# Routing tokens to experts: the choice spread over 128 columns, digits found by turns on the vector engine, the last route without a search

## The chip, the cores and the metric

One Trainium2 chip, one core. The metric is the time of one execution on the device in microseconds (us). Engines: PE (TensorE, matmuls), DVE (VectorE), ACT (ScalarE), POOL (GpSimd), SP (SyncE, which issues most DMAs).

## The reference, cut to what matters

```python
attn_out = _attn_ref(q, k, v)                    # 4 x 8 heads, 576 positions, 64 wide
x = attn_out.transpose(0, 2, 1, 3).reshape(2304, 512)

# _moe_ref: E = 8 experts, cap = 2304 // 8 = 288 tokens each
logits = x @ w_gate
for idx in np.argsort(-logits.flatten()):
    tok, e = int(idx) // E, int(idx) % E
    if assigned[tok] >= 0 or counts[e] >= cap:
        continue
    assigned[tok] = e; counts[e] += 1
for e in range(E):
    mask = assigned == e
    out[mask] = np.maximum(x[mask] @ w1[e], 0) @ w2[e]       # 512 -> 1024 -> 512

# _moe2_ref, on all tokens
h = out @ w_in                                               # 512 -> 2048
return (np.maximum(h, 0) + alpha * np.minimum(h, 0)) @ w_out # 2048 -> 512
```

The greedy assignment in the order of the sorted logits is what the routes below compute without a sort. Every token gets an expert, and every expert exactly 288 tokens.

## The kernel before, in words

The first part of the program is the attention with the gate logits; it ends at about 220 us of the span and is the same in both kernels. Its logits lie in SBUF as 128 partitions x 18 tokens x 8 experts.

**Passes.** The second part goes through the experts in the order in which they become full: eight passes, k = 0 to 7. A pass multiplies the 288 tokens of one expert. Its first half has 8 steps for `x @ w1` and `@ w2` (`pe_first`, `pe_second`, two steps apart), its second half 16 steps for `@ w_in` and `@ w_out` (`pe_third`, `pe_fourth`, two steps apart). Each product of 32-bit numbers is three matmuls in fp32r, of a high and a low part (`three`, L939 to L941): ACT writes the high part (`hid`, `xy`, weights), DVE the low part (raw minus high). The second half works on 256 tokens (384 in passes 3 and 7), the rest is carried over (`LEFT`).

**A route** finds the expert of the next pass and its tokens. Route k + 1 runs inside pass k, cut into pieces that alternate between PE (`pe_route`) and DVE (`dve_route`); only route 0 has no pass beside it. `dve_prepare` (five parts) picks for each free token its best open expert (`choice`, a 0/1 row of 8) and cuts the 32 bits of that logit into six digits of 5, 5, 5, 5, 6 and 6 bits. Then each of the six levels finds, for all experts at once, the digit of the threshold. On DVE, L1172 makes a table of 18 x 32 (or 64) ones and zeros, "this token's place is at least j". On PE, the choice piece (L957) is 18 matmuls, with `choice[:, t, :]` as weights (128 rows x 8 columns) and the table as moving data. They give, on 8 partitions, how many tokens of each expert reach j. DVE compares this with the room of each expert (`cap8`, L1174). One matmul with ones (L960) brings the result to all 128 partitions, and DVE counts the j that any expert reaches (`any_v`, `reach`, L1168), subtracts, scales and adds the next digit (L1169, L1170). After the search come a piece that counts (L962), the selection of the fullest expert (L1185 to L1193, which lets SP load its weights), two pieces that rank tokens (L965), and the ids piece (L968: 18 matmuls, `onehot` as 128-column weights). From it come the ids for the indirect gather of the rows (`gather` on POOL, L1484).

**The order of the work around the change** is written by hand. `PLACES` numbers the gaps between two blocks of matmuls in a pass, two in each step. `ROUTE` lists the pieces and parts with the number of places after each. `dve_parts`, `pe_piece` and `prepare_parts` are filled from it, and `pe_pass` and `dve_pass` issue at each place what is due there. The end of a pass also holds, from the last steps of the second half on: two weight units of the next expert (ACT L1418, DVE L1354), the transposes of the gathered rows (`pe_turn`, L983; the third of them waits for the first low part of x), ACT's and DVE's copies of them (L1425, L1251), and the output rows. An engine takes its instructions strictly in order, so what waits on DVE or ACT holds up all that stands behind it.

In route 0 DVE has, after each of the six tables, the low parts of two resident weight units (`DVE_UNIT`, L1354). They need the high parts of ACT (L1418), and these the raw weights, which SP loads after the attention's last store.

Of the kernel before, what the change touches and what calls it, by code (L numbers as in the profile page):

```python
# [631 lines left out]
def route_consts(nc, sb, T, NT, E, J, SLOTS):  # L632
    f = {}
    f["digit_at"] = sb("digit_at", [T, J], F32)
    f["slot_at"] = sb("slot_at", [T, SLOTS], F32)
# [5 lines left out]
    f["before"] = sb("before", [T, T], BF16)  # L641
    return f
# [35 lines left out]
def early_buffers(sb, T, NT, E, J, LEVELS, JT, RAW, DM, FC2, SLOTS):  # L678
# [21 lines left out]
    cap8 = sb("cap8", [E, 1], F32)  # L700
    cap_d = sb("cap_d", [T, E], F32)
# [21 lines left out]
    onehot = sb("onehot", [T, NT, SLOTS], BF16)  # L723
    id_parts = sb("id_parts", [SLOTS, JT, 2], F32)
# [6 lines left out]
    return (open_l, best, pick, pick_n, choice, free, flip, key, digits_i, digits, place, enough, any_v, reach,  # L731
            over_t, tie, choice2, taken, need, room, cap8, cap_d, penalty, full, fullest, sel, junk, expert_f,
# [4 lines left out]
def experts(nc, logits, w1, w2, w_in, w_out, alpha, x_dram, out, ident, f, early, consts_made, n_consts, TILE, SLOTS, psum, sem, sb, over):  # L737
# [19 lines left out]
    RADIX = [1 << bits for bits in DIGIT_BITS]  # L757
    assert sum(DIGIT_BITS) == 32 and max(RADIX) == J
# [9 lines left out]
    def units_of_step(j):  # L768
# [18 lines left out]
    (open_l, best, pick, pick_n, choice, free, flip, key, digits_i, digits, place, enough, any_v, reach,  # L787
     over_t, tie, choice2, taken, need, room, cap8, cap_d, penalty, full, fullest, sel, junk, expert_f,
# [3 lines left out]
    flat_onehot = onehot[:].rearrange("p t m -> p (t m)")  # L792
    at_least = [flat_onehot[:, 0:NT * j].rearrange("p (t j) -> p t j", t=NT) for j in RADIX]

# [22 lines left out]
    step = sem("route_step")  # L817
    begun = sem("begun")
# [7 lines left out]
    PIECES = 2 * LEVELS + 4  # L826
# [31 lines left out]
    for i in range(1, 2 * LEVELS):  # L858
        ROUTE.append((i, 0, 1 if i % 2 else 2))
    ROUTE += [(2 * LEVELS, 0, 2), (2 * LEVELS + 1, 0, 3), (2 * LEVELS + 1, 1, 2), (2 * LEVELS + 2, 0, 2),  # L860
              (2 * LEVELS + 2, 1, 2), (2 * LEVELS + 2, 2, 1), (2 * LEVELS + 3, 0, 2), (2 * LEVELS + 3, 1, 1),
              (2 * LEVELS + 3, 2, 2), (2 * LEVELS + 3, 3, 2), (PIECES, 0, 1)]
    PREPARE = 5
    ASKS = {i: max(p for q, p, _ in ROUTE if q == i) for i in range(PIECES)}
    ASKS[2 * LEVELS + 2] = 1
    dve_parts, pe_piece, at = {}, {}, 0
    for i, part, length in ROUTE:
        if i > 0:
            dve_parts.setdefault(PLACES[at], []).append((i, part))
        at += length  # L870
        if i < PIECES and part == ASKS[i]:
            pe_piece[PLACES[at]] = i
    assert at <= len(PLACES) - 6 and len(pe_piece) == PIECES
    prepare_parts = {}
    for part in range(PREPARE):
        prepare_parts[PLACES[at]] = part
        at += 1

    DVE_UNIT = {2 * m: (2 * m, 2 * m + 1) for m in range(LEVELS)}
# [70 lines left out]
    def pe_route(e, k, i):  # L950

        e.wait_ge(asked, k * PIECES + i + 1)
        if i < 2 * LEVELS:
            radix = RADIX[i // 2]
# [6 lines left out]
        elif i == 2 * LEVELS:  # L961
# [97 lines left out]

    def pe_pass(e, k, more):  # L1060

        for s in range(FIRST):
            if s < FC:
                pe_first(e, k, s)
            if more and 2 * s in pe_piece:
                pe_route(e, k + 1, pe_piece[2 * s])
# [4 lines left out]
        for s in range(SECOND):  # L1071
# [3 lines left out]
            if more and at in pe_piece:  # L1075
                pe_route(e, k + 1, pe_piece[at])
# [593 lines left out]
```

## Time and profile before

| what | value |
|---|---|
| three runs | 949.95, 966.96, 967.49 us, median 966.96 |
| the profiled execution, its own time | 959.19 us |
| its span on the core | 957.5 us |
| mean granted TensorE clock, of full speed | 0.93 |
| PE busy | 889.8 us (93%) |
| PE weight loads | 792.1 us (83%) |
| DVE busy | 644.9 us (67%) |
| ACT busy | 333.1 us (35%) |
| POOL busy | 143.6 us (15%) |
| the chain that ended last | PE 82%, DVE 6%, SP's queue 5%, the others under 3% each |

Matmuls are pipelined: the duration of one is its latency, and the pace is the distance between the starts of two. Busy time of an engine that nobody waits for costs nothing. A timeline row has the start, the duration, the instruction and, in brackets, the idle time of the engine before it with what ended it. PEclk is the granted clock of TensorE, 1.00 being 2.4 GHz and 0.50 being 1.2 GHz. An instruction with an accumulated output (such as L1168) shows a second short record that reads the accumulator.

### The profile page before, as it was taken

Reading aid. Unit: us, or ns where it says so; the run is one execution under the profiler, and the core shown is the slowest. Engines: PE = TensorE matmul, PEld = TensorE weight load, DVE = VectorE, ACT = ScalarE, POOL = GpSimd, SP = SyncE. Lnnn points to the kernel's source line nnn. Section 1 sums busy time; section 2 is a strip of 40 time slices with the busy share of each in tenths; the row PEclk is TensorE's granted clock in tenths of the full one; section 3 lists DMA queues with packets and bytes.
Section 4 is the critical chain, followed back from the end, with each engine's and each line's share of the span. In section 5 each row is a group of like instructions: output and inputs, shape, how many; then the busy total and the mean of one; then the engine's idle time right before and its main releaser. Section 6 shows DMA issues by size and latency. Waiting matters only on the chain.

```text
span 957.5 us, 19340 instructions
## 1 busy us (share of the span) xinstructions
PE 889.8 (93%) x7228; PEld 792.1 (83%) x7228; DVE 644.9 (67%) x1810; ACT 333.1 (35%) x1050; POOL 143.6 (15%) x182
## 2 busy tenths in 40 slices
PE   7989999982189999999999999999999999999996
PEld 6678787872188889899899989898898998999995
DVE  4365755657868986787777666667767776875432
ACT  4645856763044333224214311331242142133111
POOL 4552634430000020011011001100110110020001
PEclk9567986995579999999999999999999999999998
DMA  7665561115344332213024020212121230231000
GB/s 160 152 146 126 137 153 42 43 31 154 113 124 141 89 116 67 89 42 101 25 79 130 1 89 26 76 47 89 50 89 44 75 112 1 89 100 45 1 1 34
DMA packets 122630, 77.30 MB, mean 81 GB/s; under 512 B 64232, under 2 KB 105192, under 8 KB 122536
## 3 DMA queue, kind: packets, MB, share of 16 engines
q1 hardware_dynamic: 119368, 65.83, 25.0%
q0 software_dynamic: 3168, 10.23, 3.4%
q8 instruction: 58, 0.95, 0.4%
q14 instruction: 36, 0.29, 0.1%
HBM read 66.59 MB, written 9.44 MB: 79 GB/s over the span
## 4 chain that ended last, share of the span: by engine, by line
PE 82%; DVE 6%; SPq 5%; ACT 2%; DMA 2%; issue 2%; POOL 0%; ACTq 0%; POOLq 0%; DVEq 0%
PE banks L939 22%; PE banks L940 19%; PE banks L941 19%; SPq L203 3%; PE banks L957 3%; PE banks L272 2%; PE banks L361 2%; ACT prob L529 2%; SPq L213 2%; PE banks L332 2%; PE banks L948 1%; PE banks L309 1%; PE banks L260 1%; PE banks L373 1%; PE banks L983 1%
## 5 line engine op out<-in xcount | busy, mean ns | idle before, releaser
L1449 ACT CAST hid<-act 128x256 fp32r<-128x256 f32 (+1 forms) x128 | 55.5, 434 | 326.7 <-DVE act L1278 326.7
L939 PE MATMUL banks<-xy,win 128*128 128x256 f32 (+1 forms) x480 | 144.1, 300 | 0.0
L941 PE MATMUL banks<-xy,win 128*128 128x256 f32 (+1 forms) x480 | 142.4, 297 | 0.0
L940 PE MATMUL banks<-xy,win 128*128 128x256 f32 (+1 forms) x480 | 142.2, 296 | 0.0
L1276 DVE TENSOR_SCALAR neg<-banks,alph 128x256 f32<-128x256 f32 (+1 forms) x128 | 66.2, 517 | 93.5 <-PE banks L941 81.3
L939 PE MATMUL banks<-wout,hid 128*128 128x512 f32 x288 | 116.3, 404 | 0.5 <-DVE hid L1284 0.5
L940 PE MATMUL banks<-wout,hid 128*128 128x512 f32 x288 | 113.5, 394 | 0.0
L941 PE MATMUL banks<-wout,hid 128*128 128x512 f32 x288 | 112.9, 392 | 0.0
L1484 POOL DMA_INDIRECT rows<-x_rows,id_new x24 | 23.1, 963 | 513.6 <-DVE id_new L1243 508.7
L939 PEld LDWEIGHTS banks<-xy,win 128*128 128x128 f32 x480 | 91.3, 190 | 4.8
L940 PEld LDWEIGHTS banks<-xy,win 128*128 128x128 f32 x480 | 91.2, 190 | 3.9
L941 PEld LDWEIGHTS banks<-xy,win 128*128 128x128 f32 x480 | 91.2, 190 | 0.0
L529 ACT ACTIVATE prob<-banks,nbias 96x102 f32<-96x102 f32 (+1 forms) x256 | 85.6, 350 | 14.3 <-DVE nbias L446 7.8
L939 PE MATMUL banks<-hid,w2s 128*128 128x288 f32 x256 | 79.9, 312 | 0.0
L940 PE MATMUL banks<-hid,w2s 128*128 128x288 f32 x256 | 75.4, 295 | 0.0
L941 PE MATMUL banks<-hid,w2s 128*128 128x288 f32 x256 | 75.3, 294 | 0.0
L591 POOL TENSOR_TENSOR prob<-prob,inverse 96x408 f32<-96x408 f32 (+1 forms) x80 | 61.0, 783 | 94.2 <-DVE inverse L463 89.5
L939 PE MATMUL banks<-xy,w1s 128*128 128x288 f32 x224 | 69.8, 311 | 0.1
L1354 DVE TENSOR_TENSOR w2s<-raw,w2s 128x512 fp32r<-128x512 f32 x64 | 44.0, 688 | 33.8 <-ACT w2s L1418 33.8
L940 PE MATMUL banks<-xy,w1s 128*128 128x288 f32 x224 | 66.7, 298 | 0.0
L941 PE MATMUL banks<-xy,w1s 128*128 128x288 f32 x224 | 66.5, 297 | 0.0
L941 PEld LDWEIGHTS banks<-wout,hid 128*128 128x128 f32 x288 | 54.1, 188 | 12.0
(203 smaller groups left out, 1908.6 us busy)
## 6 DMA issues: line engine op xcount, KB each, us to landing
raw<-in_moe_w SPq DMA_DIRECT2D x128, 256.0 KB, 3.6
qn<-in_q SPq DMA_DIRECT2D x48, 96.0 KB, 2.5
kn<-in_k SPq DMA_DIRECT2D x48, 96.0 KB, 2.4
vn<-in_v SPq DMA_DIRECT2D x4, 1152.0 KB
x_rows<-xs SPq DMA_DIRECT2D x24, 192.0 KB, 2.4
raw<-in_moe_w_in SPq DMA_DIRECT2D x16, 256.0 KB, 3.3
raw<-in_moe_w_out SPq DMA_DIRECT2D x16, 256.0 KB, 3.3
vw<-in_v SPq DMA_DIRECT2D x16, 204.0 KB
```

The lines of the kernel that those rows point to most:

```text
L203: e.dma_start(dst[:, r, heads], src[b, heads, r * T:(r + 1) * T].rearrange("h p d -> p h d")).then_inc(qk_in[half], 16)
L213: e.dma_start(vw[lo:hi, b % 2, j, :].rearrange("p (h d) -> p h d", h=H), vt[b, s0:s0 + hi - lo]).then_inc(vw_in[b % 2], 16)
L529: last = nc.scalar.activation(prob[0:rows, ring, at * width:(at + 1) * width], pS[u % 2][0:rows, g, n * width:(n + 1) * width], ACT.Exp, b ...
L591: nc.gpsimd.tensor_tensor(p, p, inv.unsqueeze(2).to_broadcast([rows, heads, width]), ALU.mult).then_inc(normed, 1)
L939: nc.tensor.matmul(out_ap, a_hi, b_hi, start=start, stop=False)
L940: nc.tensor.matmul(out_ap, a_lo, b_hi, start=False, stop=False)
L941: return nc.tensor.matmul(out_ap, a_hi, b_lo, start=False, stop=stop)
L957: last = nc.tensor.matmul(pR[0:E, 0:radix], choice[:, t, :], at_least[i // 2][:, t, :], start=(t == 0), stop=(t == NT - 1))
L1276: v.tensor_scalar(neg[:, 0:n], pH[j % 2][:, 0:n], 0.0, alph[:, j:j + 1], ALU.min, ALU.mult).then_inc(neg_made, 1)
L1354: v.tensor_tensor(unit_dst(n, resident, 1), raw[:, raw_slot(k, n)[0], :], unit_dst(n, resident, 0).bitcast(F32), ALU.subtract).then_inc(lo ...
L1449: nc.scalar.copy(hid[:, (FC + j) % 3, 0, 0:CHUNK[k]], act[:, j % 2, 0:CHUNK[k]]).then_inc(h_hi, 1)
L1484: nc.gpsimd.indirect_dma_start(out=rows[0:n, j, :], out_offset=None, in_=x_dram, in_offset=bass.IndirectOffsetOnAxis(ap=id_new[0:n, j:j + ...
```

## The change

1. **The choice over 128 columns.** ACT copies `choice` 16 times side by side into `choice_rows` (`act_spread`, 128 x 2304 in bf16, in the buffer of `onehot`). The choice piece takes it as weights of 128 columns, so partition p of the result holds the counts of expert p mod 8, and every expert is there on all partitions' groups of 32.
2. **Digits by turns.** The ones-matmul is gone. DVE compares and sums in one instruction (`own_reach`), transposes the sums in blocks of 32 x 32 (`reach_row`), takes the maximum (`reach`), and subtracts and adds the next digit in one instruction. Instead of scaling the place at each level, digits and tables are scaled by a power of two beforehand (`UNIT`, `scaled_at`). The room stands per partition (`cap`). A level is one PE piece and one DVE part where it was two of each.
3. **The last route without a search.** For expert 7, which takes all tokens that are left, the search, the count and the first rank are left out (`last_parts`, `last_piece`, `first_piece`), and its prepare parts too.
4. **Places.** The lengths in `ROUTE` change: 4 places for each level where it was 1 and 2, and 2 where it was 3 after the selection. Before: 37 places up to the end of a route, now 40; the prepare parts follow behind. `act_spread` for route k + 2 stands in pass k behind the hid cast of step 14 of the second half (`SPREAD_AFTER`).
5. The tables have their own buffer (`tables`), `digits_i` lies in `open_l`, and `slot_at` is bf16.

```diff
+    UNIT = [1.0]
+    for radix in RADIX[1:]:
+        UNIT.append(UNIT[-1] / radix)
...
-    for i in range(1, 2 * LEVELS):
-        ROUTE.append((i, 0, 1 if i % 2 else 2))
-    ROUTE += [(2 * LEVELS, 0, 2), (2 * LEVELS + 1, 0, 3), (2 * LEVELS + 1, 1, 2), (2 * LEVELS + 2, 0, 2),
...
+    for i in range(1, LEVELS):
+        ROUTE.append((i, 0, 4))
+    ROUTE += [(LEVELS, 0, 2), (LEVELS + 1, 0, 2), (LEVELS + 1, 1, 2), (LEVELS + 2, 0, 2),
...
 def pe_route(e, k, i):
-            if i % 2 == 0:
-                for t in range(NT):
-                    last = nc.tensor.matmul(pR[0:E, 0:radix], choice[:, t, :], at_least[i // 2][:, t, :],
-                                            start=(t == 0), stop=(t == NT - 1))
-            else:
-                last = nc.tensor.matmul(pR[0:T, 0:radix], f["ones"][0:E, :], enough[:, 0:radix], start=True, stop=True)
+        if i < LEVELS:
+            if i == 0:
+                e.wait_ge(choice_spread, k + 1)
+            for t in range(NT):
+                last = nc.tensor.matmul(pR[0:T, 0:RADIX[i]], choice_rows[:, t, :], at_least[i][:, t, :],
+                                        start=(t == 0), stop=(t == NT - 1))
...
 def dve_prepare(e, k, part):
         elif part == 4:
-            do(v.tensor_copy(digits[:], digits_i[:]))
...
-            do(v.tensor_copy(place[:, 0, :], digits[:, 0, :]))
+            for l in range(LEVELS):
+                do(v.tensor_scalar(digits[:, l, :], digits_i[:, l, :], float(RADIX[l]) if l else 0.0, UNIT[l],
+                                   ALU.add, ALU.mult), wait=l == LEVELS - 1)
...
 def dve_route(e, k, i, part=0):
+        def find_reach(l):
+            do(v.tensor_scalar(enough[:, 0:RADIX[l]], pR[0:T, 0:RADIX[l]], cap[:], None, ALU.is_ge, ALU.add,
+                               accum_out=own_reach[:]))
+            do(v.transpose(reach_row[:], own_reach[:].to_broadcast([T, 32])))
+            do(v.tensor_scalar(reach_junk[:], reach_row[:], UNIT[l], None, ALU.mult, ALU.max, accum_out=reach[:]))
...
-                    do(v.tensor_scalar(any_v[:, 0:above], pR[0:T, 0:above], 0.0, None, ALU.is_gt, ALU.add, accum_out=reach[:]))
-                    do(v.tensor_scalar(here, place[:, (l - 1) % 2, :], reach[:], float(radix), ALU.subtract, ALU.mult))
-                    do(v.tensor_tensor(here, here, digits[:, l, :], ALU.add))
...
+                find_reach(i - 1)
+                do(v.scalar_tensor_tensor(here, place_of(i - 1), reach[:], digits[:, i, :], ALU.subtract, ALU.add))
...
+def act_spread(e, k):
+        e.wait_ge(step, k * STEPS + CHOSEN)
+        wait(e, answered, k * PIECES)
+        nc.scalar.copy(choice_rows[:].rearrange("p t (m e) -> p t m e", e=E),
+                       choice[:].unsqueeze(2).to_broadcast([T, NT, T // E, E])).then_inc(choice_spread, 1)
...
 def scalar(e):
+        e.wait_ge(consts_made, n_consts)
+        for l in range(LEVELS):
+            nc.scalar.activation(f["scaled_at"][l][:], f["digit_at"][:, 0:RADIX[l]], ACT.Copy, scale=UNIT[l]
+                                 ).then_inc(digits_scaled, 1)
+        act_spread(e, 0)
         over(e)
         for k, n in FIRST_UNITS[:SOON + AHEAD]:
             act_weights(e, k, n)
+        act_spread(e, 1)
```

`vector` also makes the constant `own_expert` by one more reduction and waits for `digits_scaled` ahead of the first prepare part.

DVE's order in route 0, between two tables, is this before (a table, two weight units, and the level's small steps up to the next table):

```order
L1172 TENSOR_TENSOR onehot<-place,digit_at 128x576
L1354 TENSOR_TENSOR win<-raw,win 128x512
L1354 TENSOR_TENSOR wout<-raw,wout 128x512
L1174 TENSOR_SCALAR enough<-banks,cap8 8x32
L1168 TENSOR_SCALAR any_v,reach<-banks 128x32
L1169 TENSOR_SCALAR place<-place,reach 128x18
L1170 TENSOR_TENSOR place<-place,digits 128x18
```

and this after:

```order
L1207 TENSOR_TENSOR tables<-digits,scaled_at 128x576
L1393 TENSOR_TENSOR win<-raw,win 128x512
L1393 TENSOR_TENSOR wout<-raw,wout 128x512
L1191 TENSOR_SCALAR enough,own_reach<-banks,cap 128x32
L1193 STREAM_TRANSPOSE reach_row<-own_reach 128x32
L1194 TENSOR_SCALAR reach_junk,reach<-reach_row 128x32
L1205 SCALAR_TENSOR_TENSOR place<-digits,reach 128x18
```

Where `enough` was followed by a wait for PE's L960, the four small steps now follow each other on DVE.

DVE's order in steps 14 and 15 of the second half of pass 1 is this before (`neg`, `act`, `hid` are the step's own work, `w1s` a weight unit of the next expert):

```order
L1276 TENSOR_SCALAR neg<-banks,alph 128x256
L1278 SCALAR_TENSOR_TENSOR act<-banks,neg 128x256
L1284 TENSOR_TENSOR hid<-act,hid 128x256
L1354 TENSOR_TENSOR w1s<-raw,w1s 128x512
L1276 TENSOR_SCALAR neg<-banks,alph 128x256
L1278 SCALAR_TENSOR_TENSOR act<-banks,neg 128x256
L1284 TENSOR_TENSOR hid<-act,hid 128x256
L1354 TENSOR_TENSOR w1s<-raw,w1s 128x512
```

and this after, from behind the three first rows of step 14:

```order
L1165 TENSOR_TENSOR pick<-pick,pick_n 128x144
L1166 TENSOR_TENSOR choice<-pick,free 128x144
L1393 TENSOR_TENSOR w1s<-raw,w1s 128x512
L1170 TENSOR_SCALAR flip_bits<-best 128x18
L1171 TENSOR_TENSOR key<-best,flip_bits 128x18
L1173 TENSOR_SCALAR open_l<-key 128x18 x6
L1315 TENSOR_SCALAR neg<-banks,alph 128x256
L1317 SCALAR_TENSOR_TENSOR act<-banks,neg 128x256
L1323 TENSOR_TENSOR hid<-act,hid 128x256
L1178 TENSOR_SCALAR digits<-open_l 128x18 x6
L1393 TENSOR_TENSOR w1s<-raw,w1s 128x512
```

The prepare parts 2, 3 and 4 have moved into these two steps; before, they stood in steps 12 and 13. On ACT the same place reads after the change (casts of `hid` for steps 14 and 15, the spread and a weight unit between them):

```order
L1490 CAST hid<-act 128x256
L1515 COPY onehot<-choice 128x2304
L1459 CAST w1s<-raw 128x512
L1490 CAST hid<-act 128x256
L1473 CAST xy<-xy 128x4x64
```

Without the second row this is ACT's order before.

## Rows read from the trace of the kernel before

**Rows 1.** Busy time by stretch: start:end, length, busy us (count) by engine, PEclk, DMA

```profile
120.00:140.00 20.00, 18.99 (x210) 16.28 (x208) 10.49 (x28) 12.13 (x56) 7.42 (x10) 0.87 0.64 158
140.00:160.00 20.00, 20.00 (x142) 15.62 (x142) 9.41 (x19) 11.70 (x60) 7.51 (x8) 0.53 0.28 65
...
240.00:260.00 20.00, 4.14 (x59) 2.95 (x59) 16.69 (x63) 1.23 (x2) 0.00 (x0) 0.50 0.35 105
...
400.00:500.00 100.00, 100.00 (x773) 90.84 (x772) 75.86 (x236) 25.20 (x56) 6.16 (x6) 1.00 0.22 68
```

**Rows 2.** Timeline of DVE in the first route: start us, us, instruction, [idle before]

```profile
226.63 0.69 DVE L1354 TENSOR_TENSOR win<-raw,win 128x512 fp32r<-128x512 f32 x1 [1.09 <-ACT win L1418]
...
228.23 0.24 DVE L1174 TENSOR_SCALAR enough<-banks,cap 8x32 bf16<-8x32 f32 x1
228.76 0.19 DVE L1168 TENSOR_SCALAR_CACHE_REDUCE any_v<-banks 128x32 f32<-128x32 f32 x1 [0.30 <-PE banks L960]
...
229.48 0.76 DVE L1172 TENSOR_TENSOR onehot<-place,digit_at 128x576 bf16<-128x576 f32 x1
...
231.36 0.23 DVE L1174 TENSOR_SCALAR enough<-banks,cap 8x32 bf16<-8x32 f32 x1
```

**Rows 3.** Timeline of PE around two pieces of a route, in pass 1

```profile
436.74 0.29 PE L941 MATMUL banks<-xy,w1s 128*128 128x288 f32 x1
436.97 0.60 PE L957 MATMUL banks<-onehot,choice 128*8 128x32 bf16 x18
...
437.74 0.30 PE L940 MATMUL banks<-xy,w1s 128*128 128x288 f32 x1
437.87 0.29 PE L941 MATMUL banks<-xy,w1s 128*128 128x288 f32 x1
...
439.06 0.29 PE L941 MATMUL banks<-xy,w1s 128*128 128x288 f32 x1
439.28 0.18 PE L960 MATMUL banks<-enough,ones 8*128 8x32 bf16 x1
...
439.63 0.30 PE L940 MATMUL banks<-hid,w2s 128*128 128x288 f32 x1
```

**Rows 4.** Timeline of PE around the ids piece, in pass 1

```profile
416.29 0.28 PE L940 MATMUL banks<-xy,win 128*128 128x256 f32 x1
416.41 0.28 PE L941 MATMUL banks<-xy,win 128*128 128x256 f32 x1
416.53 0.61 PE L968 MATMUL banks<-ids,onehot 128*128 128x6 bf16 x18
...
417.31 0.39 PE L940 MATMUL banks<-wout,hid 128*128 128x512 f32 x1
417.54 0.39 PE L941 MATMUL banks<-wout,hid 128*128 128x512 f32 x1
```

**Rows 5.** Groups of weight loads from 300 us on: count, busy us, mean ns, idle before

```profile
L957 PEld LDWEIGHTS banks<-onehot,choice 128*8 128x8 bf16 x666 | 19.0, 85 | 6.2 <-issue 4.0 <-DVE onehot L1172 1.4
...
L968 PEld LDWEIGHTS banks<-ids,onehot 128*128 128x128 bf16 x126 | 3.6, 96 | 1.0 <-DVE onehot L1237 0.6 <-issue 0.2
```

**Rows 6.** Timeline of ACT near the end of pass 1

```profile
427.11 0.41 ACT L1449 CAST hid<-act 128x256 fp32r<-128x256 f32 x1 [2.17 <-DVE act L1278]
427.42 0.62 ACT L1418 CAST w1s<-raw 128x512 fp32r<-128x512 f32 x1
```

**Rows 7.** Timeline of DVE at the end of pass 1

```profile
428.54 0.48 DVE L1276 TENSOR_SCALAR neg<-banks,alph 128x256 f32<-128x256 f32 x1 [0.53 <-PE banks L941]
...
430.54 0.42 DVE L1251 TENSOR_TENSOR xy<-banks,xy 128x256 fp32r<-128x256 f32 x1
430.87 0.41 DVE L1284 TENSOR_TENSOR hid<-act,hid 128x256 fp32r<-128x256 f32 x1
```

**Rows 8.** Timeline of PE at the end of pass 1

```profile
431.97 0.50 PE L983 MATMUL banks<-ident,rows 96*128 96x96 f32 x4
432.24 0.48 PE L939 MATMUL banks<-wout,hid 128*128 128x512 f32 x1
```

More of the change, by code:

```diff
@@ L641, in route_consts @@
     f["before"] = sb("before", [T, T], BF16)
+    f["own"] = sb("own_expert", [T, E], F32)
+    f["scaled_at"] = [sb(f"scaled_at{l}", [T, 1 << bits], BF16) for l, bits in enumerate(DIGIT_BITS)]
     return f
@@ L730, in early_buffers @@
     alph = sb("alph", [128, FC2], F32)
-    return (open_l, best, pick, pick_n, choice, free, flip, key, digits_i, digits, place, enough, any_v, reach,
-            over_t, tie, choice2, taken, need, room, cap8, cap_d, penalty, full, fullest, sel, junk, expert_f,
+    return (open_l, best, pick, pick_n, choice, choice_rows, tables, free, flip, key, digits_i, digits, place, enough, own_reach,
+            reach_row, reach_junk, reach, over_t, tie, choice2, taken, need, room, cap, penalty, full, fullest, sel, junk, expert_f,
             expert_i, need1, mine, tied, upto, rowsum, rank, take, member, gone, mem, past, slot, in_tile, ids,
@@ L785, in experts @@
     rows = sb("rows", [SLOTS, JT, DM], F32)
-    (open_l, best, pick, pick_n, choice, free, flip, key, digits_i, digits, place, enough, any_v, reach,
-     over_t, tie, choice2, taken, need, room, cap8, cap_d, penalty, full, fullest, sel, junk, expert_f,
+    (open_l, best, pick, pick_n, choice, choice_rows, tables, free, flip, key, digits_i, digits, place, enough, own_reach,
+     reach_row, reach_junk, reach, over_t, tie, choice2, taken, need, room, cap, penalty, full, fullest, sel, junk, expert_f,
      expert_i, need1, mine, tied, upto, rowsum, rank, take, member, gone, mem, past, slot, in_tile, ids,
@@ L876, in experts @@
         prepare_parts[PLACES[at]] = part
+        if part == 2:
+            SPREAD_AFTER = min(PLACES[at] // 2 - FIRST, FC2 - 1)
         at += 1
-    DVE_UNIT = {2 * m: (2 * m, 2 * m + 1) for m in range(LEVELS)}
+    DVE_UNIT = {m: (2 * m, 2 * m + 1) for m in range(LEVELS)}
     SOON = 2 * len(DVE_UNIT)
@@ L1058, in pe_fourth, with pe_place @@
             last.then_inc(h_used, 1)
+    def pe_place(e, k, more, place):
+        i = piece_at(k + 1, place) if more else None
+        if i is not None:
+            pe_route(e, k + 1, i)
     def pe_pass(e, k, more):
@@ new lines, in place_of @@
+        def place_of(l):
+            return digits[:, 0, :] if l == 0 else place[:, l % 2, :]
+        if i > 0 and part == 0 and i > first_piece(k):
+            e.wait_ge(answered, pieces_to(k, i))
+        if i < LEVELS:
+            here = place_of(i)
+            if i > 0:
+                find_reach(i - 1)
+                do(v.scalar_tensor_tensor(here, place_of(i - 1), reach[:], digits[:, i, :], ALU.subtract, ALU.add))
+            each = [T, NT, RADIX[i]]
+            ask(v.tensor_tensor(at_least[i], bc(here, 2, each), bc(f["scaled_at"][i][:], 1, each), ALU.is_ge))
+        elif i == LEVELS:
+            find_reach(LEVELS - 1)
+            here = place_of(LEVELS - 1)
@@ L1309, in routing @@
             if more:
-                for part in dve_parts.get(at, []):
+                for part in parts_at(k + 1, at):
                     dve_route(e, k + 1, *part)
-                if at in prepare_parts:
+                if k + 2 < E - 1 and at in prepare_parts:
                     dve_prepare(e, k + 2, prepare_parts[at])
-        if more:
+        if k + 1 < E - 1:
             dve_route(e, k + 1, 0)
```

130 lines of the change are left out of this document (67 added, 63 removed).

## The prediction

> **What bounds the kernel now.** I read the busy times by stretch first. From about 276 us to the end TensorE (PE) is the bound: between 400 and 500 us it is busy for all of the 100.00 us at PEclk 1.00, with DVE at 75.86 and ACT at 25.20 [rows 1]. So whatever leaves PE's queue in a pass shortens the kernel one for one, as long as nobody starts to make PE wait. Between 220 and 260 us it is the other way round: PE is busy 4.14 of 20 us, at PEclk 0.50, and DVE 16.69 [rows 1]. There the first route runs with no expert's matmuls beside it, so its chain of dependent steps is the time. Then I read PE's timeline around the pieces of a route, then DVE's in the first route, last all three engines at the end of a pass, where the change puts new work.
>
> A piece costs more than its matmuls show. Neighbouring 288-column matmuls start 0.13 us apart (437.74, 437.87). From the one ahead of a choice piece (436.74) to the second behind it (437.74) are 1.00 us, where two steps would be 0.26: the piece takes 0.74 us of PE [rows 3]. The single ones-matmul (L960) takes 439.63 - 439.06 - 0.26 = 0.31 us [rows 3], for one instruction of 32 columns. The ids piece (L968), also 18 small matmuls but with full 128-column weights, takes 417.31 - 416.41 = 0.90, less one step of 0.12 (416.29 to 416.41) and one of 0.23 (417.31 to 417.54): 0.55 us [rows 4].
>
> **The change part by part**, against the profiled execution's own 959.2 us (span 957.5 and 1.7 around it).
>
> *1. The ones-matmuls go in the six passes that still search.* Passes 0 to 5 each route one expert, with six of them: 36 x 0.31 = 11.2 us off PE.
>
> *2. The choice is spread over 128 columns.* The 6 x 18 matmuls of a route stay, with weights 128x128 in place of 128x8. The trace shows both kinds: 18 matmuls with 8-column weights and 32 moving columns are one block of 0.60 us, 18 with 128-column weights and 6 moving columns one of 0.61 [rows 3, 4], so the matmuls follow each other at the same pace, some 25 ns; what differs is the entry and exit, 0.74 against 0.55. After the change the choice pieces have the shape of the ids piece in this respect. I take 0.55, so 36 x 0.19 = 6.8 us. The bounds: gain 6.8; loss, if the longer load shows, 96 - 85 = 11 ns on each of 36 x 18 = 648 loads [rows 5], 7.1 us. I take the gain, since the 0.61 block has these very loads in it. The two 64-column pieces of a route go at the same price.
>
> Here two rules pull in opposite ways. The trace shows 0.61 us for a block with 128-column loads and 0.60 for one with 8-column loads [rows 3, 4]. The Trainium skill, "TensorE: Matmul & The Clock Gate" (Step-by-step: what each phase is for), says that loading weights takes time by their column count; by that rule the change loads 16 times as much, and this part would be a loss, at most the 7.1 us above. By these rows the trace does not agree where other matmuls cover the load. The same skill, "TensorEngine Tiling (Array Packing)", Key Properties, says "Mode switching requires drain"; a matmul with 8 weight columns or 8 rows is such a smaller tile, and by that rule part 1 and part 2 are both gains. The 0.74 and 0.31 against 0.55 for the full shape agree with it [rows 3, 4].
>
> *3. The last route has no search.* Pass 6 loses six choice pieces and six ones-matmuls, 6 x (0.74 + 0.31) = 6.3 us, and two more single matmuls (L962, L965), each between nothing and the 0.31 of L960; I take 0.3 for both. Together 6.6.
>
> *4. The chain of the first route.* One level takes 231.36 - 228.23 = 3.13 us [rows 2]. From its compare (228.23) to the next table (229.48) it is 1.25: compare, PE's ones-matmul and the way there and back, count, two small steps. Now these four follow on DVE alone: compare with sum, transpose, maximum, subtract-and-add. The compare has a row (0.24), and so has a 32-wide op with a sum (0.19, [rows 2]) for the maximum; with the wait between them I give each 0.24. No transpose is in the trace: between 0.1 and the 0.69 of a 128x512 op; it is 32 wide, so I take 0.24. Subtract-and-add 0.27. Sum 0.99, gain 0.26 for each of five levels and some 0.2 at the end: 1.5 us (bounds -0.8 to 2.5, the transpose's). The table and two weight units (228.23 to the next compare, less the 1.25: 1.9 us) stay. PE's 18 matmuls after each table are covered by those two units, as now.
>
> *5. New work before the first route.* Six small activations, then DVE's six new scale steps in place of four others, one reduction more, and ACT's spread of the choice. ACT's price: 0.41 for 256 elements, 0.62 for 512 [rows 6], so 0.82 ns for one more; 2304 elements make 0.20 + 1.89 = 2.1 us, an estimate from these two rows (lower bound 1.4, upper 4.2 if every element took twice as long). It is hidden behind the digit steps and behind the first raw weights: DVE's first unit idles 1.09 us for ACT, which waits for a DMA, and starts at 226.63, with the next compare at 228.23 [rows 2]. The table must come over 1 us late to show. I take nothing; without that cover up to 1.5 us. The spread for expert 1 falls into the gather of the first rows, nothing as well.
>
> *6. The end of a pass gets fuller.* Routes take three places more, so the five prepare parts end in steps 14 and 15 of the second half, beside the two weight units that are already there, and ACT's spread of 2.1 us stands in step 14 between two hid casts, with a wait for DVE's choice in front. Behind it on ACT are one weight cast and the hid cast of step 15, and behind that the x casts; on DVE late prepare parts push everything of step 15. Now DVE idles 0.53 us ahead of step 15, then ends x at 430.87 and the last low part some 0.33 later [rows 7]; PE wants them at 431.97 and 432.24 [rows 8], so the slack is about 1.1. DVE gets three prepare parts there, 16 small ops, at most 3.8 us at the 0.24 of the compare [rows 2]; several run without a wait between them, so I take 2.3, against a free 0.53 and what step 14 has left, about 0.3: it is 1.4 late, less 1.1 slack, so 0.3, and ACT's last cast may add as much. I take 0.5 in each of five passes (those that prepare an expert that is searched): a loss of 2.5 us, bounds 0 and 2.1 each (a whole spread), so 0 to 10.5.
>
> Sum: -11.2 - 6.8 - 6.6 - 1.5 + 2.5 = -23.6 us: 935.6 for an execution like the profiled one. The three times shown are 949.95, 966.96 and 967.49, median 966.96, so the profiled one lies 7.8 below the median and 9 above the fastest. From the median the same sum gives 943.4. Four executions average 960.9, and less 23.6 that is 937.3: I predict 937.
>
> **The rivals.**
> *A. The longer loads show.* Part 2 turns from -6.8 to +7.1. For it: the groups of loads, 96 against 85 ns [rows 5]. Against it: the equal blocks. The sum is then -9.7, and 937.3 becomes 951.2: within 2%.
> *B. The end of the pass takes over.* ACT's spread costs its whole 2.1 us in five passes: +10.5 in place of +2.5. For it: everything of step 15 is queued behind it. Against it: ACT is busy 25.20 of 100 us [rows 1]. 937.3 + 8 = 945.3, still a gain, but within 2%.
> *C. The clock falls.* PE's PEclk is 0.87 in 120 to 140 and 0.53 in 140 to 160, though PE is busy 18.99 and 20.00 us of 20 there [rows 1]: after short gaps it ran a whole stretch at the lower level, 1.2 of 2.4 GHz. If the new wait at the end of a pass (part 6) did that, 20 us at the lower level would cost 10 us each time, in five passes 50 us: 937.3 + 50 = 987, slower. It decides from three such falls on (30 us against the gain of 23.6). Against it: the wait would be a few tenths, and in 400 to 500 no piece of any kind made the clock fall.
> *D. The change shortens PE but the runs differ.* The fastest and slowest of before lie 17.5 us apart; a lucky set of either kernel moves the ratio by up to 1%, to either side.
>
> **How the numbers follow.** The forecast has 0.64 (D included), A 0.14, B 0.17, C 0.05. 2% is about what a measurement of this kernel can tell from no change, here 19 us. The forecast lies 4 to 5 us beyond it; of its 0.64 I put 0.60 on faster by over 2% and 0.04 within. Of A and B, which miss the line by a few us, 0.12 may still come out above it, 0.18 within and 0.01 below -2% the other way. That makes 0.72, 0.22 and, with C, 0.06. The range: with part 6 free and part 4 at its best the sum is -27.1, so 933.8; the single runs shown reach 9 us below their middle, which makes the low end 924. Upward A gives 951.2, and 2 us of B beside it 953; all bad bounds at once would reach past 960, and C past that, which stay out with about 1 in 10. The range is 924 to 953.
>
> **What would show it.** Right: no L960 group; each choice piece takes 0.55 to 0.6 of PE by the same subtraction; PE has only the pieces of rank and ids in pass 6; a level of the first route takes 2.9 us; PE waits in few places by a few tenths, all near the turns at the end of a pass. Wrong: choice pieces at 0.74 or more (A); waits of PE for hid or x of over 1 us at five ends of passes, behind a spread on ACT of over 2.5 us (B); PEclk under 1.00 after 300 us (C); a transpose or a compare with sum of over 0.5 us in the first route (part 4).

## The result, and the profile after

The changed kernel takes 924.82 us (median of 921.49, 923.74, 925.90, 926.14); the kernel before, with one more run beside it, 959.01 (949.95 to 967.49). The ratio, taken over undisturbed runs alone as all ratios below, is 0.974, 95% interval 0.969 to 0.979: some 25 us less. The profiled execution of after is 921.49 us long, its span 919.8, and so 37.7 less than that of before. Where that comes from shows first in the busy time by stretch of after (columns as in [rows 1]):

```profile
120.00:140.00 20.00, 18.46 (x208) 15.06 (x207) 10.47 (x29) 13.90 (x65) 6.39 (x10) 0.91 0.74 181
140.00:160.00 20.00, 20.00 (x267) 17.16 (x266) 16.91 (x39) 15.65 (x81) 14.41 (x16) 1.00 0.21 51
400.00:500.00 100.00, 99.70 (x798) 91.01 (x797) 80.75 (x255) 35.88 (x71) 10.77 (x10) 1.00 0.26 81
```

Before was at PEclk 0.53 in 140 to 160 us [rows 1]; this execution of after is at 1.00 there, with 267 PE records in the stretch for 142. The code of the attention is the same, and its end (DVE's memset of `free`) lies at 220.37 us before and 206.44 after. Another execution of after has it at 222.62, and over the fourteen profiles of this study it lies between 206 and 236. The mean PEclk from 10 to 206 us is 0.90 in this execution of after (end at 206.44), 0.82 in before (220.37), and 0.75 in e5, one of the changed kernels below (235.88). These 13.9 us are not the change's. The rest is 23.8 us (`free` to the low part is 5.8 to 6.7 over all profiles, the gather 5.2 to 6.3, so their +1.04 is scatter as well):

| stretch | before | after | |
|---|---|---|---|
| `free` to the first low part of a weight | 6.26 | 6.59 | +0.33 |
| from there to the ids of expert 0 (first route) | 32.76 | 31.43 | -1.33 |
| ids to the first transpose (gather) | 5.52 | 6.23 | +0.71 |
| to the first expert matmul | 3.70 | 3.70 | 0 |
| eight passes | 688.89 | 665.41 | -23.48 |

**A choice piece**, PE's timeline of after in pass 2 (where those of [rows 3] lie too, not in pass 1 as their heading says):

```profile
417.25 0.30 PE L970 MATMUL banks<-xy,w1s 128*128 128x288 f32 x1
417.39 0.62 PE L986 MATMUL banks<-tables,onehot 128*128 128x32 bf16 x18
...
418.07 0.30 PE L969 MATMUL banks<-xy,w1s 128*128 128x288 f32 x1
```

It takes 418.07 - 417.25 - 0.26 = 0.56 us for the 0.74 of before (0.55 in the three 32-column pieces behind it).

**A level of the first route**, DVE's timeline of after, for [rows 2]:

```profile
220.30 0.25 DVE L1191 TENSOR_SCALAR_CACHE_REDUCE enough<-banks,cap 128x32 bf16<-128x32 f32 x1
...
220.59 0.21 DVE L1193 STREAM_TRANSPOSE reach_row<-own_reach 128x32 f32<-128x32 f32 x1
220.84 0.19 DVE L1194 TENSOR_SCALAR_CACHE_REDUCE reach_junk<-reach_row 128x32 bf16<-128x32 f32 x1
...
221.07 0.24 DVE L1205 SCALAR_TENSOR_TENSOR place<-place,reach,digits 128x18 f32<-128x18 f32 x1
221.34 0.76 DVE L1207 TENSOR_TENSOR tables<-place,scaled_at 128x576 bf16<-128x576 f32 x1
...
223.22 0.24 DVE L1191 TENSOR_SCALAR_CACHE_REDUCE enough<-banks,cap 128x32 bf16<-128x32 f32 x1
```

2.92 us from compare to compare (3.13 before), 1.04 of it up to the next table (1.25). The transpose, which no row of before showed, is 0.21.

**Ahead of the first route**, ACT's timeline of after. The spread takes 2.11 us and is over before the raw weights land:

```profile
209.43 2.11 ACT L1515 COPY onehot<-choice 128x2304 bf16<-128x2304 bf16 x1 [2.74 <-DVE choice L1166]
212.28 0.62 ACT L1459 CAST win<-raw 128x512 fp32r<-128x512 f32 x1 [0.74 <-DMA raw<-in_moe_w_in]
```

**The end of pass 1**, timelines of ACT, DVE and PE, for [rows 6 to 8]:

```profile
407.68 2.11 ACT L1515 COPY onehot<-choice 128x2304 bf16<-128x2304 bf16 x1 [0.49 <-DVE choice L1166]
409.69 0.62 ACT L1459 CAST w1s<-raw 128x512 fp32r<-128x512 f32 x1
410.28 0.41 ACT L1490 CAST hid<-act 128x256 fp32r<-128x256 f32 x1
```

```profile
411.90 0.41 DVE L1290 TENSOR_TENSOR xy<-banks,xy 128x256 fp32r<-128x256 f32 x1
412.24 0.41 DVE L1323 TENSOR_TENSOR hid<-act,hid 128x256 fp32r<-128x256 f32 x1
```

```profile
411.90 0.40 PE L970 MATMUL banks<-wout,hid 128*128 128x512 f32 x1
412.46 0.52 PE L1010 MATMUL banks<-ident,rows 96*128 96x96 f32 x4 [0.17 <-DVE xy L1290]
```

The low part of x now begins at 411.90, and PE waits 0.17 for it; before, it began 1.4 us ahead of the transposes. PE's waits over the passes (us in total, times, longest) are few, and the first and the last of these lie in pass 0:

```profile
PE banks L977 <- DVE xy L1301: 0.7, 1, 0.7
PE banks L1010 <- DVE xy L1290: 0.7, 3, 0.2
PE banks L968 <- DVE hid L1323: 0.6, 1, 0.6
```

**What the lists don't name.** At the start of a second half PE runs a block of four low-part matmuls (`one_by_low`, L948 before, L977 after). PE's timeline, of before in pass 2, then of after in pass 2 and in pass 6, which has no search:

```profile
465.41 1.42 PE L948 MATMUL banks<-xy,win 128*128 128x256 f32 x4
466.76 0.69 PE L957 MATMUL banks<-onehot,choice 128*8 128x64 bf16 x18
```

```profile
442.76 1.10 PE L977 MATMUL banks<-xy,win 128*128 128x256 f32 x4
443.70 0.28 PE L968 MATMUL banks<-xy,win 128*128 128x256 f32 x1
...
771.04 0.64 PE L977 MATMUL banks<-xy,win 128*128 128x256 f32 x4
771.52 0.28 PE L968 MATMUL banks<-xy,win 128*128 128x256 f32 x1
```

And DVE's timeline of after, ahead of and beside that block:

```profile
440.60 1.36 DVE L1207 TENSOR_TENSOR tables<-place,scaled_at 128x1152 bf16<-128x1152 f32 x1
441.87 1.55 DVE L1301 TENSOR_TENSOR xy<-banks,xy 128x288 fp32r<-128x288 f32 x4
```

Without a wait the block takes 0.48 us up to the matmul behind it (771.04 to 771.52). It took 1.36 before and takes 0.94 now. (Of the 1.36, some 0.09 is the entry into the choice piece, which stands right behind the block there, as the one of 0.23 for 0.13 at 436.97 [rows 3].) Each of the four waits for one of DVE's four low parts of x, and these stand behind the table of a level. (That it is the table that counts, e10 shows below.) These waits are 0.2 us each on the mean, lie inside a group and count as busy. So PE was not the bound of all of the pass, as its 100.00 of 100.00 [rows 1] made it look: in some 0.8 us of passes 1, 2, 4 and 5 it waited for DVE. In pass 3, on 384 tokens, the block took 1.01 before and takes 0.69 now, as in pass 7 without a search.

### The account of a pass

The length of a pass, from its first block of four on `w1s` to the next pass's, repeats within about 0.1 us from run to run, and so single profiles can be compared by it. Pass 0 is left out: it begins at the lower clock, with 288-column matmuls 0.24 us apart, and they close up to 0.13 only 6.1 us behind the first expert matmul in before, 5.3 in after and 2.8 in e9 (84.1, 81.4 and 80.4 us):

| kernel | pass 1 | 2 | 3 | 4 | 5 | 6 | 7 |
|---|---|---|---|---|---|---|---|
| before | 79.97 | 79.96 | 101.42 | 80.11 | 79.96 | 79.96 | 101.32 |
| after | 77.46 | 77.41 | 98.03 | 77.56 | 76.95 | 73.24 | 101.33 |
| e9: after again | 77.44 | 77.37 | 98.03 | 77.53 | 76.92 | 73.29 | 101.33 |
| e7: before, part 2 alone | 78.99 | 78.97 | 100.43 | 79.10 | 79.00 | 78.97 | 101.30 |
| e2: before, part 3 alone | 79.97 | 79.93 | 101.42 | 80.10 | 79.95 | 73.20 | 101.29 |
| e1: before, ones with 128 rows | 79.19 | 79.17 | 100.57 | 79.33 | 79.18 | 79.22 | 101.25 |
| e3: after, 8-row matmul added | 78.29 | 78.20 | 99.37 | 78.33 | 77.81 | 73.20 | 101.22 |
| e4: after, 128-row one added | 77.52 | 77.43 | 98.21 | 77.58 | 77.03 | 73.22 | 101.33 |
| e6: after, spread twice | 79.41 | 78.86 | 98.22 | 79.07 | 76.94 | 73.25 | 101.29 |
| e5: lengths 3, 3, 3, 3, 3 | 77.33 | 77.34 | 98.20 | 77.48 | 77.33 | 73.20 | 101.33 |
| e8: lengths 3, 3, 3, 4, 4 | 77.46 | 77.44 | 98.79 | 77.57 | 77.46 | 73.20 | 101.28 |
| e10: lengths 4, 4, 3, 5, 4 | 77.47 | 77.39 | 98.51 | 77.55 | 76.93 | 73.25 | 101.33 |
| e11: lengths 4, 4, 3, 6, 3 | 77.13 | 77.07 | 98.52 | 77.24 | 76.64 | 73.26 | 101.29 |
| e12: lengths 4, 4, 3, 5, 3 | 77.28 | 77.29 | 98.52 | 77.45 | 76.65 | 73.19 | 101.32 |

Each start of a matmul that comes later behind its neighbour than the pace (0.132 us for 288 columns, 0.12 for 256, 0.232 for 512) is extra, and falls to what stands there. In pass 2 some 70.6 us are pace in every kernel, and the extras are:

| pass 2, us | search pieces | block of four | first low part of `hid` | turn to the next pass | rest |
|---|---|---|---|---|---|
| before | 6.41 | 0.87 | 0 | 1.31 | 0.8 |
| after | 3.41 | 0.46 | 0.29 | 1.70 | 1.0 |
| e7 | 5.50 | 0.80 | 0 | 1.32 | 0.8 |
| e1 | 5.46 | 0.92 | 0.10 | 1.32 | 0.8 |
| e3 | 4.77 | 0.25 | 0 | 1.70 | 0.9 |
| e4 | 3.59 | 0.43 | 0.26 | 1.71 | 0.9 |
| e6 | 3.41 | 0.47 | 0.30 | 3.16 | 0.9 |
| e5 | 3.44 | 0.42 | 0 | 1.31 | 1.6 |
| e8 | 3.44 | 0.83 | 0 | 1.32 | 1.3 |
| e10 | 3.43 | 0 | 0.30 | 1.71 | 1.4 |
| e11 | 3.42 | 0 | 0 | 1.73 | 1.4 |
| e12 | 3.42 | 0 | 0 | 1.95 | 1.4 |

The search lost 3.00 us in each pass. The block gained 0.41, and lost again are 0.29 at the first low part of `hid`, 0.39 at the turn and 0.2 in the rest. Pass 5 has no loss at the turn (-3.01 in all); pass 3, on 384 tokens, has none at either place, and -3.01 for the search and -0.32 for the block nearly make its -3.39. In pass 6 the search's whole 6.41 and the block's 0.88 go, and 0.6 comes back elsewhere: -6.72.

### The profile page after: what moved, and what is told of

It reads as the page before. It is cut to its first block, busy times and chain, and to the rows that moved or that the text cites. A ratio compares the mean times of both kernels' runs of the same rounds, so it can differ in the third digit from the quotient of the medians.

```text
span 919.8 us, 19018 instructions
## 1 busy us (share of the span) xinstructions
PE 852.6 (93%) x7070; PEld 767.0 (83%) x7070; DVE 629.3 (68%) x1776; ACT 348.2 (38%) x1063; POOL 143.4 (16%) x182
## 4 chain that ended last, share of the span: by engine, by line
PE 77%; DVE 10%; issue 3%; ACT 3%; DMA 3%; SPq 3%; POOL 1%; ACTq 0%; DVEq 0%; POOLq 0%
PE banks L968 20%; PE banks L969 19%; PE banks L970 19%; SPq L203 3%; ACT prob L529 2%; PE banks L986 2%; PE banks L272 2%; PE banks L309 2%; PE banks L361 2%; PE banks L332 1%; PE banks L977 1%; DMA vn<-in_v 1%; PE banks L260 1%; DVE neg L1315 1%; PE banks L973 1%
## 5 line engine op out<-in xcount | busy, mean ns | idle before, releaser
L968 PE MATMUL banks<-hid,w2s 128*128 128x288 f32 x256 | 75.9, 297 | 0.0
L970 PE MATMUL banks<-hid,w2s 128*128 128x288 f32 x256 | 75.2, 294 | 0.0
L969 PE MATMUL banks<-hid,w2s 128*128 128x288 f32 x256 | 75.2, 294 | 0.0
```

The source lines that it names most:

```text
L968: nc.tensor.matmul(out_ap, a_hi, b_hi, start=start, stop=False)
L969: nc.tensor.matmul(out_ap, a_lo, b_hi, start=False, stop=False)
L970: return nc.tensor.matmul(out_ap, a_hi, b_lo, start=False, stop=stop)
```

## The experiments

The first nine were made ahead of the account above, and their expectations speak of the prediction's terms; the last three test it. The ratios of e3, e4, e5, e8, e10 and e12 lie between 0.975 and 0.979, too near to each other to tell these kernels apart, so the passes decide.

### One part alone on the kernel before (e7, e2)

e7 has the spread and the 128-column choice, with the ones-matmuls and the old chain:

```diff
-                    last = nc.tensor.matmul(pR[0:E, 0:radix], choice[:, t, :], at_least[i // 2][:, t, :],
+                    last = nc.tensor.matmul(pR[0:T, 0:radix], choice_rows[:, t, :], at_least[i // 2][:, t, :],
```

> The kernel before with part 2 of the change alone: the choice spread by ACT and 128-column weights for the choice pieces, with the ones-matmul, the digits and the last route as before. Theory (shape): a choice piece falls from 0.74 to 0.55 us, 6 x 0.19 = 1.1 us in each of seven passes; passes 1 and 2 come from 79.97 to 78.8 us. Rival (longer loads): the 128-column loads cost more than the 8-column ones, up to 6 x 18 x 11 ns = 1.2 us in a pass; passes 1 and 2 take 81 us.

PE's timeline of e7 in pass 2:

```profile
439.12 0.29 PE L945 MATMUL banks<-xy,w1s 128*128 128x288 f32 x1
439.25 0.61 PE L963 MATMUL banks<-tables,onehot 128*128 128x32 bf16 x18
...
439.93 0.30 PE L944 MATMUL banks<-hid,w2s 128*128 128x288 f32 x1
```

439.93 - 439.12 - 0.26 = 0.55 us a piece, and 0.98 us less a pass, for six times 0.19 = 1.1. Rival A, that the longer loads show, is rejected. Only 8 and 128 columns were run, so what a number between them would cost stays open. The times of the runs (median 955.17 beside 958.77) scatter too much to tell.

e2 has the last route without a search:

```diff
+    def first_piece(k):
+        return 0 if k < E - 1 else 2 * LEVELS + 2
```

> The kernel before, with part 3 of the change alone: no search for expert 7. Theory: pass 6 loses six choice pieces and six ones-matmuls, 6 x 1.05 us, and L962 and one L965, 0.3: the stretch from the first expert matmul to the end falls from 688.9 by 6.6 to 682.3 us, all of it in pass 6. Rival: pass 6 then waits for the weights or rows of expert 7 and gives some back; then PE idles there and less than 4 us are gained.

Pass 6 fell by 6.76, and no other pass moved by over 0.03 us. The ratio is 0.995 (0.985 to 1.004).

### The price of a shape (e1, e3, e4)

e1 gives the ones-matmul of before 128 rows (`enough` has 128 partitions, all but 8 of them zero):

```diff
-                last = nc.tensor.matmul(pR[0:T, 0:radix], f["ones"][0:E, :], enough[:, 0:radix], start=True, stop=True)
+                last = nc.tensor.matmul(pR[0:T, 0:radix], f["ones"][:], enough[:, 0:radix], start=True, stop=True)
```

> The kernel before, with one edit: the ones-matmul takes all 128 rows of ones and of enough (rows 8 to 127 are zero), so its weights are 128x128 where they were 8x128. Theory (shape): the 0.31 us of a ones-matmul is mostly the change between a partly and a fully used array, so it falls to the 0.13 us that the full-shaped single matmuls L962 and L965 cost, and 42 of them in seven passes give 42 x 0.18 = 7.6 us back; from the first expert matmul to the end 688.9 becomes 681 us. Rival (count): a single bf16 matmul between fp32r ones costs 0.31 us whatever its shape; then the time stays within 1 us of 688.9.

PE's timeline of e1 in pass 2, and its waits for the tables from 300 us on:

```profile
433.87 0.29 PE L941 MATMUL banks<-xy,w1s 128*128 128x288 f32 x1
434.00 0.19 PE L960 MATMUL banks<-enough,ones 128*128 128x32 bf16 x1
...
434.25 0.30 PE L940 MATMUL banks<-hid,w2s 128*128 128x288 f32 x1
```

```profile
PE banks L957 <- DVE onehot L1172: 1.1, 6, 0.2
```

The matmul takes 434.25 - 433.87 - 0.26 = 0.12 us for the 0.31 of before, but a pass gained 0.78 instead of 1.1, and the ratio is 1.001 (0.992 to 1.011). PE now arrives before DVE's table at the 64-column pieces and waits, and a little more in the block and for `hid`.

e3 and e4 add one matmul behind each choice piece of experts 1 to 6, into columns that nobody reads, with weights of 8 rows (below) or of 128 (`[0:T, :]`):

```diff
+            if k > 0:
+                last = nc.tensor.matmul(pR[0:T, 480:512], f["ones"][0:E, :], f["before"][0:E, 0:32], start=True, stop=True)
```

> The kernel after, with one more matmul behind each of the 36 choice pieces of experts 1 to 6: weights 8x128, 32 columns, as the ones-matmul had them, its result unused. Theory (shape): it costs what a ones-matmul cost, 0.31 us, 36 x 0.31 = 11.2 us: the stretch from the first expert matmul to the end goes from 665.4 to 676.6 us. Rival (behind a choice piece it has no cost of its own, as the block has been left for bf16 anyway): under 0.1 us each, below 669 us.

> As the kernel with the added 8-row matmul, but the added one has weights 128x128. Theory (shape): it only lengthens the block by the pace of 25 ns, 36 x 0.03 = 0.9 us: 666.3 us. Rival (count): it costs as much as the 8-row one, 676.6 us.

PE's timeline in e3, then in e4, both in pass 1:

```profile
351.80 0.61 PE L986 MATMUL banks<-tables,onehot 128*128 128x32 bf16 x18
352.35 0.18 PE L989 MATMUL banks<-before,ones 8*128 8x32 bf16 x1
352.46 0.40 PE L968 MATMUL banks<-xy,w1s 128*128 128x288 f32 x1
352.70 0.29 PE L969 MATMUL banks<-xy,w1s 128*128 128x288 f32 x1
```

```profile
355.73 0.61 PE L986 MATMUL banks<-tables,onehot 128*128 128x32 bf16 x18
356.20 0.18 PE L989 MATMUL banks<-before,ones 128*128 128x32 bf16 x1
356.22 0.38 PE L968 MATMUL banks<-xy,w1s 128*128 128x288 f32 x1
356.44 0.29 PE L969 MATMUL banks<-xy,w1s 128*128 128x288 f32 x1
```

The search grew by 1.36 us a pass in e3, 0.23 for each matmul, and by 0.18 in e4, 0.03 each. The partial shape costs, one matmul more does not. In the rows above, the way from the piece to the second matmul behind it is 0.90 us in e3 and 0.71 in e4. The pass of e3 grew by only 0.8, so that neither of e3's expectations was met, and the account says why: PE, later, waits less in the block (-0.21) and not at all for `hid` (-0.29). Pass 3 had neither wait to give back, and grew by 1.34. The 0.31 of before is so 0.12 for a matmul that stands alone between fp32r ones (e1) and 0.19 more for its 8 rows (0.20 by e3 against e4).

### The turn (e6, e5, e8)

e6 copies ACT's spread a second time behind the first.

> The kernel after with the spread of the choice made twice in each of the five places at the end of a pass (the same copy to the same tile), 2.1 us more on ACT. Theory: ACT has no slack left there, its last hid cast starts right behind the weight cast, so PE waits 1.6 to 2.1 us more at each of the five ends of passes 0 to 4 and pass 1 takes 79.1 to 79.6 us where it took 77.46; pass 5 stays at 76.95. Rival: ACT, 38% busy, hides it, and pass 1 stays within 0.3 us of 77.46.

ACT's timeline at the end of pass 1, and PE's waits from 300 us on:

```profile
417.48 2.11 ACT L1517 COPY onehot<-choice 128x2304 bf16<-128x2304 bf16 x1 [0.49 <-DVE choice L1167]
419.63 2.11 ACT L1520 COPY onehot<-choice 128x2304 bf16<-128x2304 bf16 x1
```

```profile
PE banks L1011 <- DVE xy L1291: 6.8, 4, 1.8
```

The turn grew by 1.46 us in pass 2, and the ratio is 0.985: the changed kernel has used up the slack of that turn. Pass 3 takes it nearly for nothing, pass 5 has no spread.

One of e6's four waits also cost clock. Busy time of e6 by stretch, at the end of pass 0, where PE waited 1.78 us up to 343.18 (columns as in [rows 1]):

```profile
340.00:344.00 4.00, 2.22 (x12) 1.53 (x12) 2.47 (x8) 3.28 (x7) 0.00 (x0) 1.00 0.12 27
344.00:348.00 4.00, 4.00 (x18) 3.73 (x17) 1.78 (x3) 0.61 (x2) 1.70 (x2) 0.60 0.22 82
```

After a stretch with PE busy 2.22 of 4.00 us the granted clock fell to 0.60 in the next. Pass 0 took 83.86 us for the 81.38 of after, and pass 1, in which the clock came back, 1.95 more, where passes 2 and 4, with waits of 1.6 and 1.8 us at PEclk 1.00, grew by 1.45 and 1.51. So the fall cost about 1.5 us. That is rival C's mechanism, at 1.5 us for one fall where the rival reckoned 10. The changed kernel itself, with waits of up to 0.25 us at the turns, is at PEclk 1.00 from 261 to 910 us.

e5 gives each level three places, and e8 three to the first three levels and four to the rest:

```diff
-        ROUTE.append((i, 0, 4))
+        ROUTE.append((i, 0, 3))
```

> The kernel after with 3 places for a level where it has 4, so that the route ends and the prepare parts and the spread start five places earlier (from step 11 of the second half on). Theory: passes 1, 2 and 4 of the kernel after, 77.46, 77.41 and 77.56 us, lose the 0.5 us that stands between them and pass 5 (76.95, which prepares nothing), so all come to 76.9 to 77.1, and PE no longer waits for x at the turns. Rival: with 3 places DVE's longer part of a level (1.65 us and more for 64 columns) is late for the next piece, as in the kernel with the full-shaped ones-matmul, and PE waits at the choice pieces instead; then the passes stay at 77.4 or get longer.

> The kernel after with 3 places for the first three levels that follow the first and 4 for the last two, so the part that counts comes in step 2 of the second half (after: step 3 on, in the kernel with 3 places for all: step 0, where PE waited 0.46 us for the low part of hid behind it), and the prepare parts and the spread start three places earlier. Theory: both waits are gone, the end of the pass has its slack back and the start of the second half too, and passes 1, 2, 4 and 5 all take 76.9 to 77.1 us: 5 x 0.5 = 2.3 us less than the kernel after, which only the pass lengths show. Rival: the count part (1.8 us of DVE) makes PE wait in step 2 as well, and the passes stay at 77.3.

PE's timeline of e5 in pass 2:

```profile
475.71 0.30 PE L989 MATMUL banks<-choice,ones 128*128 128x288 bf16 x1
476.48 0.50 PE L968 MATMUL banks<-wout,hid 128*128 128x512 f32 x1 [0.47 <-DVE hid L1323]
```

In both the loss at the turn is gone, and passes 1, 2 and 4 stay within 0.15 us all the same. Pass 5, which had no loss there, is 0.4 and 0.5 us longer, and pass 3 0.2 and 0.8. In e5 the route's count part (1.8 us of DVE) falls ahead of a low part of `hid`, and PE's wait of 0.47 us for it stands under "rest" in the table. In e8, whose expectation failed outright, a 64-wide table stands right before the second half, and the block is back at 0.83.

### The block by itself (e10, e11, e12)

```diff
-        ROUTE.append((i, 0, 4))
+        ROUTE.append((i, 0, (4, 4, 3, 5, 4)[i - 1]))
```

> The level whose table stands last ahead of the second half is moved one place earlier (lengths 4, 4, 3, 5, 4), nothing else. New theory: in the changed kernel PE waits inside its first block of four low-part matmuls of the second half (L977, banks<-xy,win) for DVE's four low parts of xy (L1301), which stand behind that level's table of 1.36 us. From the start of the block to the matmul behind it are 0.94 us in pass 2 of the changed kernel, 1.36 before the change and 0.48 in pass 6, which has no search; no list of waits names it. With the level one place (about 1.6 us) earlier the block should take 0.48 to 0.55 in passes 1, 2, 4 and 5, and those passes 0.3 to 0.5 us less (76.95 to 77.15, and 76.5 to 76.65 for pass 5), unless it comes back as a longer wait for hid; pass 3, whose block takes 0.69 in any case, stays at 98.0. Rival: the block is bound by DVE's low parts themselves, which wait for PE's second products and ACT's high parts, and not by the table: it stays at 0.9 and the passes at 77.4 and 76.9.

> As the run before, and the next level, the second with a 64-wide table, one place later (lengths 4, 4, 3, 6, 3), behind the low part of hid of step 1. Theory: the unlisted wait of PE for that low part (the first L968 of wout behind the second step's work stands 0.30 us behind its neighbour in pass 1 of the changed kernel where a step is 0.12, and takes 0.34 to its next where 0.23 is usual) goes as well, 0.29 us more in each pass with a search of 256 tokens: together 0.7 us, passes 1, 2 and 4 at 76.7 to 76.8 and pass 5 at 76.2 to 76.3. Rival: DVE's total work in the first three steps of the second half sets the time, and the wait shows one step later: then as in the run before, or 0.1 more.

> Lengths 4, 4, 3, 5, 3: as the first of these three, with everything from the count on one place earlier, so that the prepare parts and ACT's spread also come one place earlier to the turn. Theory: the 0.4 us that passes 1, 2 and 4 lose at the turn falls to 0.1 or less, on top of the 0.46 of the block: these passes at 76.6 to 76.8, pass 5 at 76.5 to 76.6 as in the first. Rival: the count part, 1.8 us of DVE, one place earlier holds up a low part of hid, as it did with three places for each level, and pass 5 shows it by 0.3 or more above that of the first run.

PE's timeline of e10 in pass 2 at the block, and its first wait from 300 us on:

```profile
451.22 0.29 PE L970 MATMUL banks<-hid,w2s 128*128 128x288 f32 x1
451.70 0.40 PE L968 MATMUL banks<-hid,w2s 128*128 128x288 f32 x1 [0.20 <-DVE w2s L1393]
...
454.38 0.64 PE L977 MATMUL banks<-xy,win 128*128 128x256 f32 x4
```

```profile
PE banks L968 <- DVE w2s L1393: 0.9, 5, 0.2
```

The block takes 0.48 us: it was the table that held it, and the rival fell. But the pass stays at 77.39. The table now stands ahead of the low part of a weight unit, for which PE's second products wait (451.70, 0.35 us later than its pace). e11 takes away the wait for `hid` too, and there the gain is real, 0.3 us in each of these passes, about half of what was expected. But pass 3, which had nothing to win, loses 0.5, and passes 1 to 7 together are 581.2 us for 582.0. Its ratio of 0.961 (0.950 to 0.973) overlaps that of after, and the passes show 0.8 us of it, less than can be measured on the whole. e12 moved the end of the route forward as well, and its turn grew instead (1.95): its theory fell. PE now waits there for the low part of `hid`, as PE's timeline of e12 shows in pass 2 (and alike in passes 0, 1 and 4):

```profile
514.08 0.50 PE L968 MATMUL banks<-wout,hid 128*128 128x512 f32 x1 [0.36 <-DVE hid L1323]
```

e9 is the changed kernel once more.

> The kernel after once more, beside the one with mixed places on one chip. Theory: passes 1, 2, 4 and 5 come out as before, 77.46, 77.41, 77.56 and 76.95 us within 0.1, as they depend on the order alone; single runs go above 935 us where PE's clock falls in the attention, as it did in some runs of the kernel before. Rival: the after kernel never has such a run (its first four did not), because the change touched the attention after all.

929.48 us (926.41 to 936.46), ratio 0.977 (0.971 to 0.983). Every pass from 1 to 7 is within 0.05 us of the first profile. Two of its six runs went above 935 us, and its profile, of 936.16 us, has the end of the attention at 222.62: the theory held.

## Why the prediction was right, and in what not

The forecast was 937 (924 to 953), measured were 924.8 and, in e9, 929.5. Its sum was -23.6, the profile has -23.8 behind the attention, and the ratio of 0.974 is -25. That the first two lie so close is luck in part: the stretches that the sum spoke of gave -24.8 (passes -23.5 for -22.1, first route -1.3 for -1.5), and the scatter ahead of the first route and in the gather took 1.0 back.

1. *Ones-matmuls (-11.2) and choice (-6.8).* Right: -3.00 a pass, as 6 x (0.31 + 0.19). For the choice the equal blocks of rows 3 and 4 spoke rightly: e7 shows 16 times the columns with less time, where matmuls follow each other at 25 ns. The Trainium skill, "TensorE: Matmul & The Clock Gate" (Step-by-step: what each phase is for), has loading take time by column count; e7's pieces do not show it. e3 and e4 show 0.23 us for a matmul of 8 rows and 0.03 for one of 128. The Trainium skill, "TensorEngine Tiling (Array Packing)" (Key Properties), says "Mode switching requires drain". These two prices agree with it, though that a matmul of 8 rows switches the mode is the forecast's reading, which no run shows by itself.
2. *Last route, -6.6.* Measured -6.72 and, alone, -6.76, but not by the terms given: the two more single matmuls (0.3) are small beside the block's wait (0.88), which the forecast did not have, and the 0.6 that came back.
3. *First route, -1.5.* Measured -1.33; a level 2.92 for 2.87.
4. *New work before it, 0.* Right; the spread is 2.11 for 2.1.
5. *End of the pass, +0.5 in five.* About +0.4 at the turn in passes 1, 2 and 4, 0 in pass 3; pass 0, where PE waits 0.25 at its turn, is alike.
6. *What failed* is a reading: "TensorE (PE) is the bound", with each us out of its queue worth one us. PE waited some 0.8 us in passes 1, 2, 4 and 5, inside a busy block, and the change moved that wait to 0.46 and made another of 0.29. The two nearly cancel in these passes, so the sum came out right for a reason it didn't know. The passes gained 1.4 us beyond the forecast, and 0.9 of that is pass 3: 0.5 because the turn took nothing there, 0.3 because its block lost all of its wait, with no new one. Pass 0 has 0.3, and its clock rose 0.8 us earlier behind the first expert matmul, so this part tells nothing of the change.
7. *The median* lies 8 to 12 us below the forecast. For the profiled pair that is the attention, whose scatter rival D named at 1%, and of which no term spoke. Of the 37.7 us between the two profiles, 13.9 are the attention's.

## What to carry to other kernels

Price a small matmul by what it does to the starts around it: a shape of 8 rows or 8 columns between full ones cost about 0.2 us each time, and filling it up with copies cost PE nothing, but ACT a copy of 2.11 us, which the turn of the pass felt. Before calling an engine the bound, compare the same block in a pass with and without the work that another engine does there, since a wait inside a group reads as busy. Work moved along a tight chain moves its wait: six orders of the route gave pass 2 at 77.07 to 77.44 us. A wait that grows to over 1.5 us can cost clock besides (e6).

## What the runs showed of the hardware

- One bf16 matmul of 128 rows and 32 columns between fp32r matmuls costs 0.12 us, of 8 rows 0.31; behind a bf16 block 0.03 and 0.23.
- A block of 18 takes 0.61 us with 128-column loads and 0.60 with 8-column ones, and with its entry and exit 0.55 and 0.74.
- In the attention, whose code is the same in all of these kernels, the stretches at half the granted clock differ from run to run (0.53 and 1.00 in 140 to 160 us), and its end varies by up to 29 us. What starts these falls no run here shows.
- In the passes the granted clock fell once, in e6, behind a wait of 1.78 us: 1.00 in a stretch of 4 us with TensorE busy for 2.22, then 0.60 in the next. The same profile has a stretch at the end of pass 4 with a wait of 1.77 us, TensorE busy for 2.23 of 4 us, and no fall.
